# Fewer low halves inside the first route, and layer three opened by the high products of two tiles

**Trace summary.** How to read it: one execution, slowest core, us unless ns; L and a number is a source line. 1 busy time by engine, 2 the same in 40 slices (tenths; PEclk the granted TensorE clock), 3 DMA queues, 4 the chain that set the end, 5 groups by cost and what they waited for, 6 DMA issues and landing times.

```text
span 895.5 us, 19701 instructions
## 1 busy us (share of the span) xinstructions
PE 827.0 (92%) x7504; PEld 742.9 (83%) x7504; DVE 623.9 (70%) x1731; ACT 311.5 (35%) x974; POOL 126.1 (14%) x164
## 2 busy tenths in 40 slices
PE   7889989721999999999999999999999999999995
PEld 6667777511988998999999988999998999999994
DVE  4476766486889877877787666777877878765342
ACT  2648777431542331142143112421431242143111
POOL 5543645101000200110020001101100110100001
PEclk9579999955999999999999999999999999999998
DMA  9997874114542413130231301312403222140000
GB/s 167 180 151 170 166 151 149 54 49 143 152 132 83 133 52 96 43 109 8 88 118 37 95 1 51 107 41 69 127 9 96 57 96 64 58 126 1 0 1 36
DMA packets 123534, 77.59 MB, mean 87 GB/s; under 512 B 65136, under 2 KB 106096, under 8 KB 123440
## 3 DMA queue, kind: packets, MB, share of 16 engines
q1 hardware_dynamic: 115472, 60.79, 27.3%
q0 software_dynamic: 3168, 10.23, 3.7%
q10 hardware_dynamic: 4800, 5.31, 2.0%
HBM read 66.87 MB, written 9.44 MB: 85 GB/s over the span
## 4 chain that ended last, share of the span: by engine, by line
PE 80%; DVE 10%; ACT 4%; issue 2%; DMA 2%; POOL 1%; SPq 1%; ACTq 0%; DVEq 0%; POOLq 0%
PE banks L1000 22%; PE banks L1001 21%; PE banks L1002 21%; PE banks L1018 2%; PE banks L287 2%; ACT prob L582 2%; PE banks L1009 1%; DMA vn<-in_v 1%; PE banks L398 1%; PE banks L305 1%; PE banks L1044 1%; PE banks L1005 1%; PE banks L1006 1%; PE banks L345 1%; DVE win L1416 1%
## 5 line engine op out<-in xcount | busy, mean ns | idle before, releaser
L1510 ACT CAST hid<-act 128x256 fp32r<-128x256 f32 (+1 forms) x128 | 55.5, 434 | 323.2 <-DVE act L1340 323.2
L1000 PE MATMUL banks<-xy,win 128*128 128x256 f32 (+1 forms) x480 | 143.6, 299 | 0.0
L1002 PE MATMUL banks<-xy,win 128*128 128x256 f32 (+1 forms) x480 | 142.1, 296 | 0.0
L1001 PE MATMUL banks<-xy,win 128*128 128x256 f32 (+1 forms) x480 | 142.0, 296 | 0.0
L1338 DVE TENSOR_SCALAR neg<-banks,alph 128x256 f32<-128x256 f32 (+1 forms) x128 | 66.2, 517 | 93.0 <-PE banks L1002 80.8
L1000 PE MATMUL banks<-wout,hid 128*128 128x512 f32 x288 | 116.7, 405 | 0.6 <-DVE hid L1346 0.6
L1001 PE MATMUL banks<-wout,hid 128*128 128x512 f32 x288 | 113.2, 393 | 0.0
L1002 PE MATMUL banks<-wout,hid 128*128 128x512 f32 x288 | 112.8, 392 | 0.0
L1000 PEld LDWEIGHTS banks<-xy,win 128*128 128x128 f32 x480 | 91.3, 190 | 4.1
L1001 PEld LDWEIGHTS banks<-xy,win 128*128 128x128 f32 x480 | 91.2, 190 | 3.9
L1545 POOL DMA_INDIRECT rows<-x_rows,id_new x24 | 23.2, 966 | 495.4 <-DVE id_new L1305 490.5
(11 more groups left out here) (205 smaller groups left out, 1780.9 us busy)
## 6 DMA issues: line engine op xcount, KB each, us to landing
raw<-in_moe_w SPq DMA_DIRECT2D x128, 256.0 KB, 3.5
qn<-in_q SPq DMA_DIRECT2D x32, 144.0 KB, 4.1
vn<-in_v SPq DMA_DIRECT2D x4, 1152.0 KB
vw<-in_v SPq DMA_DIRECT2D x32, 128.0 KB, 4.9
raw<-in_moe_w_in SPq DMA_DIRECT2D x16, 256.0 KB, 3.5
raw<-in_moe_w_out SPq DMA_DIRECT2D x16, 256.0 KB, 3.3
kn<-in_k SPq DMA_DIRECT2D x28, 144.0 KB, 4.5
x_rows<-xs ACTq DMA_DIRECT2D x16, 232.0 KB
```

Source lines behind the costliest of these rows:

```text
L1000: nc.tensor.matmul(out_ap, a_hi, b_hi, start=start, stop=False)
L1001: nc.tensor.matmul(out_ap, a_lo, b_hi, start=False, stop=False)
L1002: return nc.tensor.matmul(out_ap, a_hi, b_lo, start=False, stop=stop)
L1510: nc.scalar.copy(hid[:, (FC + j) % 3, 0, 0:CHUNK[k]], act[:, j % 2, 0:CHUNK[k]]).then_inc(h_hi, 1)
```

**Starting point.**

- median of 3 runs: 900.32 us (897.75 to 906.51)
- the profiled execution: 897.22 us
- its span in the trace: 895.5 us
- PE busy: 827.0 us (92%)
- DVE busy: 623.9 us (70%)
- ACT busy: 311.5 us (35%)
- first route, 179.0 to 215.6 us: DVE busy: 31.33 us of 36.6
- the same stretch: PE busy, granted clock: 6.39 us, 0.52
- from 256 us to the end: PE busy, granted clock: 629.15 us of 639.5, 1.00

**Reference program.**

```python
def _moe_ref(x, w_gate, w1, w2):
    logits = x @ w_gate
    order = np.argsort(-logits.flatten())
    for idx in order:                       # greedy: best pairs first, CAP = N / E tokens per expert
        tok, e = (int(idx) // E, int(idx) % E)
        if assigned[tok] >= 0 or counts[e] >= cap:
            continue
        assigned[tok] = e
        counts[e] += 1
    for e in range(E):
        mask = assigned == e
        out[mask] = np.maximum(x[mask] @ w1[e], 0.0) @ w2[e]

def _moe2_ref(x, w_in, w_out, alpha):
    h = x @ w_in
    g = np.maximum(h, 0.0) + alpha * np.minimum(h, 0.0)
    return g @ w_out

# x = attention(q, k, v), 2304 tokens x 512; E = 8 experts, F = 1024; then moe2 with d_ff = 2048
```

**Modification.** Three parts. In the first route each of the six digits is followed by one low half instead of two; a seventh and an eighth stand in two later waits of the route, and the remaining four of the twelve come after the route, behind the preparation of the second route. In the order of the transfers they then stand behind the first two units of the first expert. For the first route, where the penalty is zero and every token is free, the addition of the penalty and the product with `free` are left out. In layer three the products of tiles 0 and 1 with the high part of y are all made first, then the products with its low part.

```diff
-    DVE_UNIT = {2 * m: (2 * m, 2 * m + 1) for m in range(LEVELS)}
-    SOON = 2 * len(DVE_UNIT)
-    FIRST_UNITS = [(None, n) for n in range(SOON)] + [(0, n) for n in range(AHEAD)]
+    LOW_AT = {(2 * m, 0): m for m in range(LEVELS + 1)}
+    LOW_AT[2 * LEVELS + 3, 3] = LEVELS + 1
+    SOON = 12
+    FIRST_UNITS = [(None, n) for n in range(len(LOW_AT))] + [(0, n) for n in range(AHEAD)]
+    FIRST_UNITS += [(None, n) for n in range(len(LOW_AT), SOON)]
...
+    def pe_third_high(e, k, j):
+
+        e.wait_ge(h_lo, k * NC + FC + j + 1)
+        if k == 0:
+            wait_low(e, None, 2 * j)
+        if j == 0 and LEFT[k] > 0:
+            e.wait_ge(left_hi, lefts_to(k))
+        for c in range(DC):
+            if j == 0:
+                e.wait_ge(y_hi, k * DC + c + 1)
+            two_by_high(pH[j % 2][:, 0:CHUNK[k]], win[:, 0, j, c, :], win[:, 1, j, c, :], xy[:, 0, c, 0:CHUNK[k]], c == 0)
+
+    def pe_third_low(e, k, j):
+        if j == 0 and LEFT[k] > 0:
+            e.wait_ge(left_lo, lefts_to(k))
+        for c in range(DC):
+            if j == 0:
+                e.wait_ge(y_lo, k * DC + c + 1)
+            last = one_by_low(pH[j % 2][:, 0:CHUNK[k]], win[:, 0, j, c, :], xy[:, 1, c, 0:CHUNK[k]], c == DC - 1)
+        last.then_inc(h_in_psum, 1)
+
     def pe_third(e, k, j):
 
-        if j >= 2:
+        if j == 0:
+            pe_third_high(e, k, 0)
+            pe_third_high(e, k, 1)
+            pe_third_low(e, k, 0)
+        elif j == 1:
+            pe_third_low(e, k, 1)
+        else:
             e.wait_ge(act_made, k * FC2 + j - 1)
-        else:
-            e.wait_ge(h_lo, k * NC + FC + j + 1)
-        if isinstance(k, int) and k == 0:
-            wait_low(e, None, 2 * j)
-        out_ap, y = pH[j % 2][:, 0:CHUNK[k]], xy[:, :, :, 0:CHUNK[k]]
-        if j == 0:
-            if LEFT[k] > 0:
-                e.wait_ge(left_hi, lefts_to(k))
-                e.wait_ge(left_lo, lefts_to(k))
-            for c in range(DC):
-                e.wait_ge(y_hi, k * DC + c + 1)
-                two_by_high(out_ap, win[:, 0, j, c, :], win[:, 1, j, c, :], y[:, 0, c, :], c == 0)
-            for c in range(DC):
-                e.wait_ge(y_lo, k * DC + c + 1)
-                last = one_by_low(out_ap, win[:, 0, j, c, :], y[:, 1, c, :], c == DC - 1)
-        else:
+            if k == 0:
+                wait_low(e, None, 2 * j)
+            out_ap, y = pH[j % 2][:, 0:CHUNK[k]], xy[:, :, :, 0:CHUNK[k]]
             for c in range(DC):
                 last = three(out_ap, win[:, 0, j, c, :], win[:, 1, j, c, :], y[:, 0, c, :], y[:, 1, c, :], c == 0, c == DC - 1)
-        last.then_inc(h_in_psum, 1)
+            last.then_inc(h_in_psum, 1)
...
-            do(v.tensor_tensor(open_l[:], logits[:], bc(penalty[:], 1, per_token), ALU.add))
-            do(v.tensor_reduce(best[:], open_l[:], AX.X, ALU.max))
+            if k > 0:
+                do(v.tensor_tensor(open_l[:], logits[:], bc(penalty[:], 1, per_token), ALU.add))
+            do(v.tensor_reduce(best[:], offered[:], AX.X, ALU.max))
...
+        elif part == 2 and k == 0:
+            do(v.tensor_tensor(choice[:], pick[:], bc(pick_n[:], 2, per_token), ALU.is_equal))
         elif part == 2:
             do(v.tensor_tensor(pick[:], pick[:], bc(pick_n[:], 2, per_token), ALU.is_equal))
             do(v.tensor_tensor(choice[:], pick[:], bc(free[:], 2, per_token), ALU.mult))
...
         for i, part, _ in ROUTE:
             dve_route(e, 0, i, part)
-            if i in DVE_UNIT and part == 0:
-
-                if DVE_UNIT[i][0] == 0:
+            if (i, part) in LOW_AT:
+
+                if LOW_AT[i, part] == 0:
                     over(e)
-                for n in DVE_UNIT[i]:
-                    dve_weights(e, None, n)
+                dve_weights(e, None, LOW_AT[i, part])
         for n in range(AHEAD):
             dve_weights(e, 0, n)
         for part in range(PREPARE - 2):
             dve_prepare(e, 1, part)
+        for n in range(len(LOW_AT), SOON):
+            dve_weights(e, None, n)
```

More of the change, by code:

```diff
@@ L1166, in experts @@
     STEPS = 9 + LEVELS + 1 + GROUPS + 3 * LEVELS - 2 + 4 + 7 + 5 + 4 + 3 + 5 + 5 + 3 + 2
+    LESS = 2
     def stepper(e, k):
@@ L1173, in do @@
             if wait:
-                e.wait_ge(step, k * STEPS + n_steps[0])
+                e.wait_ge(step, k * STEPS - (LESS if k > 0 else 0) + n_steps[0])
         return do
@@ L1184, in dve_prepare @@
         per_token = [T, NT, E]
+        offered = logits if k == 0 else open_l
         if part == 0:
             n_steps[0] = 0
-            do(v.tensor_tensor(open_l[:], logits[:], bc(penalty[:], 1, per_token), ALU.add))
-            do(v.tensor_reduce(best[:], open_l[:], AX.X, ALU.max))
+            if k > 0:
+                do(v.tensor_tensor(open_l[:], logits[:], bc(penalty[:], 1, per_token), ALU.add))
+            do(v.tensor_reduce(best[:], offered[:], AX.X, ALU.max))
         elif part == 1:
-            do(v.tensor_tensor(pick[:], open_l[:], bc(best[:], 2, per_token), ALU.is_equal))
+            do(v.tensor_tensor(pick[:], offered[:], bc(best[:], 2, per_token), ALU.is_equal))
             do(v.tensor_tensor(pick[:], pick[:], bc(f["first_wins"][:], 1, per_token), ALU.mult))
             do(v.tensor_reduce(pick_n[:], pick[:], AX.X, ALU.max))
+        elif part == 2 and k == 0:
+            do(v.tensor_tensor(choice[:], pick[:], bc(pick_n[:], 2, per_token), ALU.is_equal))
         elif part == 2:
@@ L1305, in dve_route @@
             v.tensor_copy(id_new[:], id_f[:]).then_inc(ids_known, 1)
-            assert n_steps[0] == STEPS, (n_steps, STEPS)
+            assert n_steps[0] == STEPS - (LESS if k == 0 else 0), (n_steps, STEPS)
     def dve_x(e, k, j):
```

**Outcome.** Faster: a run takes 0.55% less time than it did.

| | before | changed |
|---|---|---|
| median | 899.14 us (895.82 to 906.51, 20 executions) | 894.87 us (890.78 to 899.72, 20 executions) |
| ratio | | 0.9945, 95% interval 0.9927 to 0.9963 |
| profiled execution: time, span | 897.22 us, 895.5 us | 896.69 us, 894.9 us |

The account below looks back on a forecast made before the run. VectorE was taken to bound the first route and TensorE the stretch behind it. Savings of 3.7 us (first route, gather cost included) and 1.5 us (layer three) made about -5.2 us: 895.1 us, range 890.5 to 898.5 us.

Parts of the forecast that it names:

- One low half per digit: First route, six digits: the second low half only delays the next comparison; one less in each saves 3.6 us.
- The two steps left out: First route on VectorE: leaving out the neutral addition and the product by `free` saves 0.7 us.
- The seventh low half: First route: it stands in a wait a little shorter than itself and costs +0.15 us.
- The gather: Gather behind the first route: weight transfers come nearer to it and cost it +0.4 us.
- the four moved low halves: During the gather: they need 2.4 us, find VectorE idle for 4.02 us, and so are free.
- Layer three: Opening of layer three: -2.6 us in six 256-token experts, +0.3 and +0.8 us in two 384-token ones, sum -1.5 us.
- the activation of the first tile: Layer three, before the third tile: TensorE waits for it, so 256-token experts keep about 0.4 of 0.7 us.

**Why the prediction was right.**

The prediction said 895.1 us, in a range of 890.5 to 898.5 us, most likely within 1% of before, by a saving of 3.7 us in the first route and 1.5 us in layer three. The kernel took 894.87 us, a ratio of 0.9945 (0.9927 to 0.9963), which is -4.9 us; a second measurement gave 0.9943. That the two medians lie only 0.2 us apart is in part luck: the forecast took its saving of 5.2 us from a median of three, 900.32 us; from the 899.14 us of twenty executions the same saving gives 893.9 us.

**Main cause.** The first route is 4.3 us shorter (36.44 to 32.11 us), since VectorE, which bounds it, makes one low half (a 128x512 block of raw weights minus its high part) in each of the six digits of the sort key and no longer two (3.6 us), and since two steps without effect are left out (0.7 us). Everything behind the gather is 1.3 us shorter, through the new opening of layer three. With only the low halves moved the route was 32.8 us and the kernel took 896.74 us (ratio 0.9964, 0.9936 to 0.9992); with only layer three changed the route stayed at 36.4 us and the ratio was 0.999 (0.9959 to 1.0022).

**One low half per digit, predicted 3.6 us.** A digit went from 3.06 to 2.46 us; six times 0.60 us is 3.6 us. The reason given was that the first low half already fills the wait for TensorE's count and the second only delays. A kernel with no low half in the digits showed how far that is true: a digit took 2.28 us and VectorE then waited 0.45 us for the count. So the first low half costs 0.18 us in most digits and the second 0.60 us.

**The two steps left out, the neutral addition of the penalty and the product with `free`, predicted 0.7 us.** Measured 0.7 us: 32.8 us of route with them, 32.1 us without.

**The seventh low half, put in a later wait of the route, predicted +0.15 us.** Measured about 0: from `choice` to `taken`, the steps on both sides of the wait, it is 0.82 us before and 0.83 us after. The wait had been read as its 0.52 us of idle time, but the low half starts 0.08 us before the step ahead of it ends (204.14 us against 203.91 + 0.31), and that step's tail and the low half overlap.

**The gather, predicted +0.4 us because weight transfers come nearer to it.** Measured 0.0 us: it took 9.5 us in both kernels, though the DMA share in it rose from 0.38 to 0.84. That was the largest single error, and in the safe direction. That the four moved low halves are free was right: VectorE's idle time at the end of the gather fell from 4.02 to 1.35 us and nothing moved.

**Layer three, predicted -2.6 us in the six experts with 256 tokens, +0.3 us and +0.8 us in the two with 384.** Measured -2.8, +0.24 and +0.94 us. The mechanism is as forecast on both sides, but for one link. With 256 tokens the four low products of the first tile ran in 0.64 us instead of 1.32 us, and about 0.3 us of that 0.7 was given back in a wait before the third tile. The forecast names the activation of the first tile for this wait; in the seven experts with a route woven in, the last to be ready was `enough`, a step of the route that VectorE makes right behind the activation, about 0.1 us after it. Only in the last expert is it the activation itself. With 384 tokens there was hardly a stall to remove, and TensorE stood still for 0.60 us before the third tile of the last expert. When those two experts were opened in the old order their stretches went back to 62.26 and 60.50 us (from 62.49 and 61.41 us), 1.1 us in all. The part behind the gather gained 1.3 us and not the 1.6 us of these stretches; 0.2 us of the difference stands between the first product with w1 and the first opening.

**What the sum hid.** The stages sum to -5.6 us and the times to -4.9 and -5.1 us, which agree within the intervals. But the traces' spans differ by 0.6 us alone, because the attention took 179.0 us in one and 184.1 us in the other. It took between 178.9 and 188.6 us in the nine traces of this study, while no other stage of one and the same kernel moved by more than 0.2 us between its two traces. A second trace of the changed kernel had 178.9 us of attention and a span of 889.6 us. The kernel with the changes to the route and layer three as before came out at a ratio of 1.0015 in one run and at 0.9967 in a second run of the same text, with the same stages behind the attention (32.1, 9.5 and 671.0 us). Over both runs, 23 executions, its median is only 0.8 us under that of the kernel before, where its stages say 3.9 us; this stays open. The prediction did not speak of this; its range of 8 us happened to be about as wide as the wandering.

**What to carry to other kernels.**

Work that fills a wait is free only up to the length of the wait: measure from step to step with none, one and two fillers (here 2.28, 2.46 and 3.06 us), and put the surplus where the engine is idle for microseconds, as in a gather. Opening a layer with products that need only early data helps where the late data really stall the engine, and takes the cover from the next wait; decide it for each size. When one stage of a kernel wanders by more than the change is worth, compare the traces stage by stage, and don't trust one timed run of a part.

**What the runs showed of the hardware.**

Late in the attention, at 121 to 128 us, TensorE pauses, waiting for nothing that the profile shows, and always at one of two places of its stream: after 1463 or after 1588 matmuls. In nine traces it stood still for 0.47 to 3.77 us; in two of them it had also paused at 52 us, for 1.10 and 0.67 us. The longest pause was in the kernel whose 384-token experts are opened as before; its timeline cuts a group of 32 matmuls in two:

```profile
120.74 0.56 PE L345 MATMUL banks<-kT,qT 64*64 64x64 f32 x19
...
125.07 0.69 PE L345 MATMUL banks<-kT,qT 64*64 64x64 f32 x13 [3.77 <-issue]
```

Its stretches of 5 us around the pause (columns: PE, PEld, DVE, ACT and POOL busy, then granted clock, DMA share, GB/s):

```profile
120.00:125.00 5.00, 1.30 (x27) 0.95 (x27) 1.19 (x5) 3.05 (x18) 1.86 (x2) 0.67 0.72 155
125.00:130.00 5.00, 4.93 (x39) 3.90 (x39) 1.15 (x2) 1.27 (x4) 1.26 (x1) 0.50 0.54 104
130.00:135.00 5.00, 5.00 (x54) 4.04 (x54) 3.19 (x7) 2.86 (x18) 1.10 (x2) 0.50 0.90 166
135.00:140.00 5.00, 5.00 (x79) 4.08 (x77) 1.88 (x6) 2.78 (x17) 1.89 (x2) 0.63 1.01 315
```

and those of the changed kernel's second trace, where the pause was 1.49 us:

```profile
120.00:125.00 5.00, 4.32 (x69) 3.36 (x70) 3.36 (x8) 4.62 (x28) 1.04 (x1) 1.00 0.91 158
125.00:130.00 5.00, 3.51 (x82) 2.82 (x80) 2.77 (x8) 2.92 (x18) 2.56 (x3) 1.00 0.63 110
130.00:135.00 5.00, 4.89 (x73) 3.70 (x72) 4.90 (x11) 3.84 (x20) 4.34 (x5) 1.00 0.72 110
135.00:140.00 5.00, 4.87 (x70) 3.92 (x71) 4.57 (x13) 3.28 (x15) 3.62 (x4) 1.00 0.97 284
```

In the long pause the granted clock falls to its lower level (1.2 GHz) and stays there until 138.7 us, although TensorE is busy all the time from 125.07 us on; around the short one it keeps 2.4 GHz. The attention was 188.55 us in the one and 178.85 us in the other. Of these 9.7 us, 2.5 us had been lost before: the 1463rd matmul ended at 121.30 us in the one and at 118.82 us in the other. The 7.2 us behind it are 2.3 us of longer pause, and the remaining 4.9 us go with the lower clock. The other traces point the same way. In the three with a pause of 0.47, 1.49 and 1.49 us the clock stayed at 1.00 there; in the six with 1.56 to 3.77 us it went to 0.50, for 3.4 to 17 us. From the end of the 1463rd matmul to the start of the 2301st it is 52.0 to 52.3 us in the three and 53.9 to 59.5 us in the six.

What TensorE waited for in the pause is most likely its own instructions. The profile counts a DMA queue of the kind `instruction` with 60 transfers of 16 KB:

```profile
q8 instruction: 60, 0.98, 0.5%
```

By the times of the single transfers in the traces, one of them landed 1.3 to 1.9 us before TensorE went on, in all nine traces; for the longest pause it started at 121.98 us, landed at 123.73 us, and TensorE went on at 125.07 us. For the two pauses at 52 us it is 1.4 us. Where the pause stands after 1463 matmuls, the eleventh transfer landed at 119.8 to 123.7 us; where it stands after 1588, the eleventh had landed at 112.4 to 115.1 us and the twelfth landed at 125.6 to 126.5 us. So the place of the pause goes with the transfer that came late. What made it late is not known, and no experiment here moved it.

The two places are 125 matmuls with 125 weight loads apart, 250 instructions. The Trainium skill, page "Runtime: NRT & Kernel Launch", section "Instruction fetch mechanics", says that an engine's instructions are refilled in blocks of 16 KiB (256 instructions) and that crossing into the next block is mostly hidden. The size of the transfers and the distance agree with the first (250 counted, without the instructions that the trace leaves out). The second agrees in that one or two of the first eighteen transfers have such a pause behind them; these pauses, 0.47 to 3.77 us, are the exceptions.

The gather of 288 rows with its turning took 9.5 us whether the DMA engines were busy for 0.38 or for 0.84 of it, and 9.2 to 9.6 us in all nine traces.
